# Scores of the fourth query tile in the banks of the attended values, and one run of score products for each pair of heads

### What is the reference?

```python
# q, k, v: (2, 8, 576, 64) float32; s: (2, 8, 576)
scores = scale * np.matmul(q, k.transpose(0, 1, 3, 2))
cum = np.cumsum(np.maximum(s, 0.0), axis=-1)
bias = -(cum[:, :, :, None] - cum[:, :, None, :])
scores = np.where(causal, -1000000000.0, scores + np.minimum(bias, 0.0))
scores = scores - np.max(scores, axis=-1, keepdims=True)
attn = np.exp(scores)
attn = attn / (np.sum(attn, axis=-1, keepdims=True) + 1e-09)
x = np.matmul(attn, v)
# x -> (1152, 512); then, for 8 experts, P[:, e] * (relu(x @ w1[e]) @ w2[e]), summed;
# then ((x @ w_a) * (x @ w_b)) @ w_out
```

### What was edited?

The scores of tile 3 are written to banks 6 and 7 (`X_BANK`) instead of 0 and 1. The transposed queries and keys of the next pair are written to banks 1 and 0 (`QK_BANK`) instead of 6 and 7. `score(k, 2)` is moved from behind unit 4 to directly behind `score(k, 1)`. The waits follow the banks: `transpose_qk` waits for `biased` of tile 1, `score(k, 2)` waits for the scaled values of pair `k - 2`, and `attend(p, g)` waits for `biased(p + 1, 3, ...)`, which reads the same bank. VectorE's and ScalarE's orders stay as they are.

```diff
+    QK_BANK = [S_BANK[1], S_BANK[0]]
...
-            bank = S_BANK[2 + r if t == 2 else r]
+            bank = X_BANK[r] if t == 3 else S_BANK[2 + r if t == 2 else r]
...
-                bank = X_BANK[i]
+                bank = QK_BANK[i]
...
-                at_least(pe, tr_lo, 3 * (p - 1) + i + 1)
-                at_least(pe, x_scaled, 2 * (p - 3) + i + 1)
+                if p > 0:
+                    pe.wait_ge(sc_done, 10 * (p - 1) + BIASED_NTH[1, 1 - i])
...
-        SCORE_TILES = [(0, [(0, 0), (1, PART)]), (2, [(2, 0)]), (0, [(3, 0)])]
+        SCORE_TILES = [(S_BANK[0:2], [(0, 0), (1, PART)]), (S_BANK[2:4], [(2, 0)]), (X_BANK, [(3, 0)])]
...
                 pe.wait_ge(tr_lo, 3 * p + 2)
-                at_least(pe, sc_done, 10 * (p - 1) + 8)
...
             else:
-                pe.wait_ge(sc_done, 10 * p + 4)
+                at_least(pe, x_scaled, 2 * (p - 1))
                 score_products(p, 2)
...
-            if p + 2 < PAIRS:
-                pe.wait_ge(tr_lo, 3 * (p + 2) + g + 1)
+            if p + 1 < PAIRS:
+                pe.wait_ge(sc_done, 10 * (p + 1) + BIASED_NTH[3, g])
             at_least(pe, x_scaled, 2 * (p - 1) + g + 1)
...
             score(k, 1)
             score_masks(k, 1)
+            score(k, 2)
+            score_masks(k, 2)
             if k < PAIRS - 1:
                 transpose_p(k - 1, 5)
                 if k != 1:
                     transpose_p(k - 1, 2)
             transpose_qk(k + 1, 0)
...
             transpose_p(k - 1, 7)
             transpose_p(k - 1, 1)
             transpose_qk(k + 1, 1)
             transpose_p(k - 1, 4)
...
-            score(k, 2)
             transpose_p(k - 1, 3)
-            score_masks(k, 2)
             transpose_p(k - 1, 6)
             score_tail(k, 0)
             transpose_p(k - 1, 0)
             score_tail(k, 1)
             spread_recips(k - 1, 1)
             spread_recips(k - 1, 0)
             attend(k - 1, 1)
             attend(k - 1, 0)
```

More of the change, by code:

```diff
@@ L888, in high_qk @@
             if i < 2:
-                copy(qk[z][:, 0, i, 0:MAIN], X_BANK[i][:, :], tr_hi)
+                copy(qk[z][:, 0, i, 0:MAIN], QK_BANK[i][:, :], tr_hi)
             else:
@@ L1250, in low_qk @@
             if i < 2:
-                dve.tensor_tensor(qk[z][:, 1, i, 0:MAIN], X_BANK[i][:, :], qk[z][:, 0, i, 0:MAIN].bitcast(F32),
+                dve.tensor_tensor(qk[z][:, 1, i, 0:MAIN], QK_BANK[i][:, :], qk[z][:, 0, i, 0:MAIN].bitcast(F32),
                                   ALU.subtract).then_inc(tr_lo, 1)
@@ L1755, in _ @@
         TERMS = ((0, 0), (1, 0), (0, 1))
-        SCORE_TILES = [(0, [(0, 0), (1, PART)]), (2, [(2, 0)]), (0, [(3, 0)])]
+        SCORE_TILES = [(S_BANK[0:2], [(0, 0), (1, PART)]), (S_BANK[2:4], [(2, 0)]), (X_BANK, [(3, 0)])]
         def score_products(p, g):
             z = p % 2
-            first, tiles = SCORE_TILES[g]
+            own, tiles = SCORE_TILES[g]
             for nth, (t, col) in enumerate(tiles):
@@ L1769, in score_products @@
                         rows = slice(r * D, (r + 1) * D)
-                        ins = pe.matmul(S_BANK[first + r][:, col:col + n], qk[z][rows, a, 0, t * PART:(t + 1) * PART],
+                        ins = pe.matmul(own[r][:, col:col + n], qk[z][rows, a, 0, t * PART:(t + 1) * PART],
                                         qk[z][rows, b, 1, 0:n], start=(nth == 0 and i == 0),
@@ L1778, in score_masks @@
                 return
-            first, tiles = SCORE_TILES[g]
+            own, tiles = SCORE_TILES[g]
             for nth, (t, col) in enumerate(tiles):
                 for r in range(2):
-                    ins = pe.matmul(S_BANK[first + r][:, col + t * PART:col + (t + 1) * PART], identb[:, :], maskb[:, :],
+                    ins = pe.matmul(own[r][:, col + t * PART:col + (t + 1) * PART], identb[:, :], maskb[:, :],
                                     start=False, stop=(nth == len(tiles) - 1))
@@ L1899, in keep_going @@
         def keep_going():
-            pe.matmul(S_BANK[0][:, 0:PART], own_half[:, :], own_half[:, :], start=True, stop=True)
+            pe.matmul(X_BANK[0][:, 0:PART], own_half[:, :], own_half[:, :], start=True, stop=True)
         pe.wait_ge(half_set, 4)
```

### What did one profiled run look like?

How to read it: one execution, slowest core, us unless ns; L and a number is a source line. 1 busy time by engine, 2 the same in 40 slices (tenths; PEclk the granted TensorE clock), 3 DMA queues, 4 the chain that set the end, 5 groups by cost and what they waited for, 6 DMA issues and landing times. The chain is left out here.

```text
span 1074.3 us, 19204 instructions
## 1 busy us (share of the span) xinstructions
PE 1069.1 (100%) x6687; PEld 965.3 (90%) x6687; DVE 710.1 (66%) x1497; ACT 425.3 (40%) x984; POOL 361.3 (34%) x493
## 2 busy tenths in 40 slices
PE   9999999999999999999999999999999999999999
PEld 7778989989898998989899898989989899898997
DVE  7789876656465665646566564756656687586682
ACT  6998536234161423415142341514334434132220
POOL 3786604223040322304032240403214285154420
PEclk9999999999999999999999999999999999999999
DMA  8772211212111121111112111111211002102002
GB/s 190 193 172 71 60 40 40 61 40 59 40 39 39 39 59 39 59 39 39 40 38 59 39 59 39 39 40 38 59 43 57 24 23 74 40 21 77 22 1 88
DMA packets 93429, 60.04 MB, mean 56 GB/s; under 512 B 32928, under 2 KB 79776, under 8 KB 93376
## 3 DMA queue, kind: packets, MB, share of 16 engines
q1 hardware_dynamic: 92144, 59.02, 19.8%
q10 hardware_dynamic: 1232, 0.33, 0.2%
HBM read 56.94 MB, written 2.40 MB: 55 GB/s over the span
## 5 line engine op out<-in xcount | busy, mean ns | idle before, releaser
L782 POOL TENSOR_TENSOR hl<-kept_c,hh 128x320 fp32r<-128x320 f32 (+1 forms) x128 | 104.9, 820 | 525.0 <-ACT kept_c L983 525.0
L2042 PE MATMUL bank<-w2h,hh 128*128 128x512 f32 x680 | 266.2, 392 | 0.0
L2044 PE MATMUL bank<-w2h,hl 128*128 128x512 f32 x680 | 264.8, 389 | 0.0
L2043 PE MATMUL bank<-w2l,hh 128*128 128x512 f32 x680 | 264.8, 389 | 0.0
L1535 DVE SCALAR_TENSOR_TENSOR acc<-bank,P,acc 128x512 f32<-128x512 f32 x135 | 101.4, 751 | 196.0 <-PE bank L2044 196.0
L1894 PE MATMUL bank<-xh,w1h 128*128 128x320 f32 (+1 forms) x704 | 210.0, 298 | 0.7 <-DVE kept_c L1364 0.7
L1364 DVE TENSOR_TENSOR kept_c<-bank,kept_c 128x256 f32<-128x256 f32 (+1 forms) x440 | 184.1, 454 | 39.0 <-PE bank L1896 35.0
L1896 PE MATMUL bank<-xh,w1l 128*128 128x320 f32 (+1 forms) x704 | 208.3, 296 | 0.0
L1895 PE MATMUL bank<-xl,w1h 128*128 128x320 f32 (+1 forms) x704 | 208.3, 296 | 0.0
L981 ACT ACTIVATE hh<-kept_c 128x256 fp32r<-128x256 f32 (+1 forms) x256 | 113.2, 443 | 156.6 <-DVE kept_c L1364 156.6
L881 ACT ACTIVATE kept_one<-bank 128x256 f32<-128x256 f32 (+1 forms) x88 | 34.8, 395 | 322.6 <-PE bank L1896 322.5
(11 more groups left out here) (162 smaller groups left out, 1434.3 us busy)
## 6 DMA issues: line engine op xcount, KB each, us to landing
raw<-in_moe_w SPq DMA_DIRECT2D x32, 512.0 KB, 3.6
raw<-in_moe_w SPq DMA_DIRECT2D x32, 256.0 KB, 2.8
raw<-in_moe_w SPq DMA_DIRECT2D x64, 128.0 KB, 2.7
bias<-cum_dram SPq DMA_DIRECT2D x14, 256.0 KB, 3.8
raw<-in_moe_w_a SPq DMA_DIRECT2D x12, 256.0 KB, 2.9
raw<-in_moe_w_b SPq DMA_DIRECT2D x24, 128.0 KB, 3.0
raw<-in_moe_w_out SPq DMA_DIRECT2D x6, 512.0 KB, 3.7
bias_tail<-cum_dram SPq DMA_DIRECT2D x16, 144.0 KB, 4.3
```

The costliest lines, as they stand in the source:

```text
L782: pool.tensor_tensor(hl[:, 3 - place, columns(b, s)], src[:, 0:width(s)], hh[:, place, columns(b, s)].bitcast(F32), ALU.subtract).then_inc ...
L2042: pe.matmul(bank, hh[:, place, at], w2h[:, place, :], start=(nth == 0), stop=False)
L2043: pe.matmul(bank, hh[:, place, at], w2l[:, place, :], start=False, stop=False)
L2044: ins = pe.matmul(bank, hl[:, 3 - place, at], w2h[:, place, :], start=False, stop=(nth == 3))
```

### How long did it take before?

| | us |
|---|---|
| median of 3 runs (lowest to highest) | 1075.88 (1075.62 to 1077.22) |
| span of the profiled execution | 1074.3 |
| PE busy in it | 1069.1 |
| DVE busy | 710.1 |
| ACT busy | 425.3 |
| POOL busy | 361.3 |
| 50 to 60 us of it: PE / DVE / ACT busy | 9.98 / 7.92 / 9.24 |

### What happened to the run time?

Run time went up by 0.70%.

| | before | changed |
|---|---|---|
| median of 5 runs, us (lowest to highest) | 1075.88 (1075.62 to 1077.59) | 1084.03 (1083.61 to 1084.30) |
| span of the profiled execution, us | 1074.3 | 1082.5 |
| PE busy, us | 1069.1 | 1071.2 |
| DVE busy, us | 710.1 | 707.8 |

The changed kernel is slower by 8.15 us. The ratio is 1.0070, with a 95% interval of 1.0059 to 1.0081. The granted clock was 1.00 in both.

A forecast was written before the change was run, and what follows sets the result against it. TensorE was taken to set the pace, with `attend` waiting for VectorE's pass over tile 3: 1.24 us less 0.1 absorbed, 1.1 us in six rounds, 1075.9 + 6.6 = 1082.5 us; range 1079 to 1086, 8 chances in 10.

The forecast's parts named there:

- the move makes unit 4 late by 0.89 us: In each attention round, tile 3's products, moved ahead of units 5, 2, 7, 1 and 4, make these 0.89 us later.
- unit 3 and all behind it keep their place until `attend`: On TensorE in a round, unit 3 and everything behind it were to start no later, 0 us of delay.
- VectorE does not profit from the early products: VectorE reads tile 3 only after copying units 4 and 3 and two subtractions; it already idled 0.86 us for unit 4.
- `attend` waits for the end of that chain, and a round grows by 1.24 us, 1.1 us after what is absorbed: TensorE stands still from 55.80 until the first pass over tile 3 ends at 57.04; earlier waits absorb about 0.1 us.
- that chain: VectorE's work from unit 4's copy to the end of its first pass over tile 3, 3.72 us.
- the sum: Six rounds of 1.1 us each make 6.6 us, added to 1075.9 us: 1082.5 us.
- the 0.1 us: Part of the 1.24 us standstill that TensorE's earlier waits in the round may absorb, leaving 1.1 us.
- six rounds pay, and in the seventh the chain ends about in time: Rounds 1 to 6 lose 1.1 us each; in the seventh VectorE's chain lacks 1.28 us of subtractions.
- nothing behind the attention gives it back: TensorE stays the bound behind the attention, so the whole 6.6 us remains.
- the early products might fill hidden waits, for about 1075 us: Rival: early products fill waits hidden in the round, `attend` starts at 56.2, a 0.5 us gap closes; within 0.2%: 0.06.

### Why was the prediction right, and where its sum fell short?

The changed kernel takes 8.15 us more (1084.03 against 1075.88 us), where 6.6 us more (1082.5 us) were predicted. The main cause is that TensorE, which sets the pace of the attention, now waits for VectorE at several places in every full round. The exponentials are transposed in pieces, units 0 to 7, which take turns in two banks, and VectorE copies units 4 and 3 out of them. The moved products no longer stand between units 4 and 3. So in rounds 2 to 6 unit 6's transposes wait 0.42 us for the copy of unit 4 out of the bank that they need, and unit 0's start 0.13 us late, behind the copy of unit 3 (it ends at 59.56, they start at 59.62). The attended products then wait 0.42 us (0.31 in round 1) for VectorE's first pass over tile 3, whose bank they now share.

A round takes 1.17 us more, which the starts in round 4 divide as follows. Unit 4 to unit 6 took 1.80 us before (51.79 to 53.59), 0.89 of them for the products that have moved away, and takes 1.38 us now (57.22 to 58.60): 0.47 us more for the rest. Unit 6 to the attended products took 2.21 us (53.59 to 55.80) and takes 3.01 us (58.60 to 61.61): 0.80 us more. Both growths are larger than the recorded 0.42 us, as PE's overlapping records hide part of a wait. Of these, 0.31 us stay in the kernel in which the pass over tile 3 ends early (2.52 us, 68.81 to 71.33 in its round 5), and 0.49 us go with it. Off this comes 0.10 us that the joined score products save. Of the 0.31 us no record names a wait; unit 0's 0.13 us are the largest piece, and what makes up the rest stays open.

Four kernels show the causes apart. With the new banks but the products in their old place the kernel took 1079.42 us. With the products moved but VectorE's passes over tile 3 ahead of the two subtractions for the next queries and keys it took 1081.22 us. With both of these, products in their old place and passes ahead, it took 1076.41 us, against 1076.14 us for the kernel before on the same chip. With the products in their old place in round 0 alone it took 1083.17 us in a single execution.

Point by point:

- **That the move makes unit 4 late by 0.89 us: right, a little large.** Counted from the attended products of the round before, VectorE's copy of unit 4 started at 7.52 us before (52.43 - 44.91) and at 8.31 us in the changed kernel (57.86 - 49.55), 0.79 us later. The other 0.1 us came back because the products of all four full tiles now run together: they take 2.31 us (64.48 to 66.79), where they took 1.53 us (58.67 to 60.20) and 0.89 us in two parts.
- **That unit 3 and all behind it keep their place until `attend`: wrong.** Counted in the same way, unit 6 started at 8.68 us before (53.59 - 44.91) and at 9.05 us in the changed kernel (58.60 - 49.55), 0.37 us later, for the copy of unit 4.
- **That VectorE does not profit from the early products: right.** It still sat idle 0.86 us for unit 4. From there to the end of the first pass it took 3.50 us (57.86 to 61.36) instead of 3.72, as unit 3's transposes now follow unit 4's directly and its copy needn't wait.
- **That `attend` waits for the end of that chain, and a round grows by 1.24 us, 1.1 us after what is absorbed: right in what bounds the round, with 1.17 us measured; the wait at that place is only 0.42 us.** The terms were off against each other: 0.79 us of delay, 0.22 us less of chain, 0.35 us by which the chain had ended behind the old start of the attended products, and 0.25 us from the end of the pass (61.36) to the start of the products (61.61), which the sum left out: 0.79 - 0.22 + 0.35 + 0.25 = 1.17. Nothing of the 0.1 us was absorbed by earlier waits; the joined products, which the sum didn't have, saved as much. On that last 0.25 us the Trainium skill, Perfetto Trace Analysis, section "Summary: the profiler window per engine type", says that the propagation of a semaphore lies outside the recorded window of a VectorE instruction; the trace agrees, as a gap lies behind the record: 0.25 us here and 0.26 us with the banks alone. How much of it is that propagation no run here separates. In round 1 it was 0.15 us (25.26 to 25.41), and behind the copy of unit 4 it was 0.05 us (58.55 to 58.60).
- **What the sum saw as one wait is more than one.** The chain was the right bound, since it ends last. But TensorE already stood still 0.42 us on the way, for unit 4's copy. So taking away the wait of `attend` alone brought back only about 3 us. Before the change the copy of unit 4 (52.43 to 53.12) ran under tile 3's products (52.32 to 53.21), and cost TensorE nothing. The Trainium skill, Perfetto Trace Analysis, section "Matmuls", says that independent groups of products should rotate through the banks so that the copying out of one overlaps the products of the next; the trace agrees and shows the size: with two banks for the transposed units, 0.89 us of other work between unit 4 and unit 6 covered the copy, and without it the wait was 0.42 us.
- **That six rounds pay, and in the seventh the chain ends about in time: the step that missed.** The chain did end in time in round 7 (95.66 against a start of the attended products at 96.62), yet the round took 10.86 us instead of 10.26 us, as the copies alone hold TensorE up: ScalarE's of unit 1 ahead of unit 3 (0.21 us), then VectorE's of units 4 and 3. Round 0 was not counted at all, since nothing is attended in it. There the moved products push back the transposes of pair 1, and ScalarE passes the delay on to round 1: with round 0 alone put back the attended products of pair 0 started 1.12 us earlier. These two, 0.60 + 1.12 us, make up the missing time. The sum by the traces is 1.12 (round 0) + 1.19 (round 1) + 5.45 (rounds 2 to 6) + 0.60 (round 7) - 0.13 (behind the loop) = 8.23 us. That rounds 1 to 6 come to 6.64 us, so near to the predicted 6.6, is in part luck. Round 5 added only 0.76 us, as the kernel before had lost 0.40 us there around the load of keys. And of the 1.19 us, 0.16 us were there before the first score products (8.21 us before, 8.37 us changed).
- **That nothing behind the attention gives it back: right.** All but 0.13 us stayed; the spans differ by 8.2 us.
- **That the early products might fill hidden waits, for about 1075 us: this did not occur.** The rounds held no hidden waits that the early products could fill; running the products together saved 0.1 us.

The timeline of PE in round 7 shows the copies at work without any wait of `attend`. Before:

```profile
85.68 0.55 PE L1842 MATMUL bank<-ident,scores 128*128 128x128 f32 x3
86.06 0.60 PE L1842 MATMUL bank<-ident,scores_tail 128*128 128x128 f32 x4
86.42 0.64 PE L1813 MATMUL bank<-qk,bd 128*128 128x288 f32 x3
...
88.26 2.93 PE L1879 MATMUL bank<-pT,vt 128*64 128x320 f32 x28
```

After:

```profile
93.53 0.55 PE L1842 MATMUL bank<-ident,scores 128*128 128x128 f32 x3 [0.21 <-ACT pT L882]
94.10 0.65 PE L1842 MATMUL bank<-ident,scores_tail 128*128 128x128 f32 x4
94.51 0.64 PE L1813 MATMUL bank<-qk,bd 128*128 128x288 f32 x3
...
96.62 2.93 PE L1879 MATMUL bank<-pT,vt 128*64 128x320 f32 x28
```

From unit 3 to unit 6 it is 0.38 us before and 0.57 us after, and from unit 6 to the attended products 2.20 and 2.52 us. The record of unit 6 (94.10) names no wait: it lies under the overlapping records of PE, and only the starts show it.

### What carries over to other kernels?

Work that stands between the write and the reuse of a bank of a small ring hides the copy out of that bank; before moving it away, read when that copy ends, and look for the next piece that needs its bank. A producer that ran earlier gained nothing here while its consumer kept its place in its own engine's order, and the bank shared with the next writer turned that place into a wait. Moving the reader ahead took this wait away, though it made nothing faster than before. Count such a cost in every round, the first and the last too, since a delayed piece reaches rounds in which the new wait itself isn't met.

### What did the runs show of the hardware?

Twenty-four score products in one run took 2.31 us, where eighteen and six in two runs took 1.53 and 0.89 us, so 0.11 us less. The attended products started 0.25 to 0.26 us after the end of VectorE's accumulator read that released them in rounds 2 to 6, and 0.15 us in round 1. Unit 6's transposes started 0.05 us after the end of the copy that released them.
